# Bucketed attention and two MLPs: six key tiles of values in one run, and single steps of scores and turns

## The diff under test

From pair 1 on, the step is a whole head: two tiles of scores, a turn, all six key tiles of the values of the pair before, a turn, and then four times one tile of scores and one turn. The lists of VectorE, ScalarE and GpSimd are set in a new order to go with it. What every instruction computes, the buffers and the semaphores stay as they were. Pair 0 is untouched.

```diff
 # TensorE
-            def two_tiles(i, j):
-                u, t = divmod(j, TILES)
-                h, n = 2 * i + u, 2 * TILES * i + j
-                scores(h, i, u, n, j, t)
-                scores(h, i, u, n + 1, j + 1, t + 1)
-                if j == 0 and i + 1 < PAIRS:
+            def head(i, u):
+                h, n, j = 2 * i + u, TILES * (2 * i + u), TILES * u
+                scores(h, i, u, n, j, 0)
+                scores(h, i, u, n + 1, j + 1, 1)
+                turn_probs(n - 3)
+                if u == 0 and i + 1 < PAIRS:
                     project(i + 1, 0)
                     project(i + 1, 1)
-                turn_probs(n - 3)
-                if i >= 1:
-                    weigh(i - 1, u, WEIGH_AT[t])
+                weigh(i - 1, u, tuple(range(TILES)))
                 turn_probs(n - 2)
+                for t in range(2, TILES):
+                    scores(h, i, u, n + t, j + t, t)
+                    turn_probs(n + t - 3)
 # ScalarE
-            def two_tiles(i, j):
...
-                if t == 0 and h >= 3:
-                    upper_x(h - 3)
-                if n > 2 * TILES:
+            def head(i, u):
+                h, n, j = 2 * i + u, TILES * (2 * i + u), TILES * u
+                if h > 2:
                     take_turned(n - 4)
+                    exponentials(n - 1, j - 1)
+                exponentials(n, j)
+                take_turned(n - 3)
+                exponentials(n + 1, j + 1)
...
+                upper_x(h - 2)
+                for t in range(2, TILES - 1):
+                    take_turned(n + t - 4)
+                    exponentials(n + t, j + t)
+                take_turned(n + 1)
...
-                take_turned(n - 3)
-                exponentials(n, j)
-                exponentials(n + 1, j + 1)
 # VectorE
-            def two_tiles(i, j):
...
-                invert(n - 1, j - 1)
-                clamp(n, j)
-                if t == 0 and h >= 3:
+            def head(i, u):
...
+                if h >= 3:
                     lower_x(h - 3)
+                clamp(n, j)
                 clamp(n + 1, j + 1)
+                invert(n - 1, j - 1)
                 take_turned(n - 3)
                 invert(n, j)
...
+                if h + 2 < NHEAD:
+                    split_lo(h + 2)
+                invert(n + 1, j + 1)
                 take_turned(n - 2)
+                for t in range(2, TILES):
+                    clamp(n + t, j + t)
+                    if t > 2:
+                        invert(n + t - 1, j + t - 1)
+                    take_turned(n + t - 3)
```

More of the change, by code:

```diff
@@ L53, in bucket_attention_and_two_mlps @@
     SCALE = float(D) ** -0.5
-    WEIGH_AT = {0: (0, 1), 2: (2, 3), 4: (4, 5)}
-    SPLIT_AT = 2
     SETS = 3
@@ L59, in bucket_attention_and_two_mlps @@
     EARLY_PAIR = PAIRS - 1 - EARLY_SLOTS
-    EARLY_AT = (4, 6)
     QC = 1.0 + 1e-6
@@ L243, in bucket_attention_and_two_mlps, with early_slot @@
         first_halves = (slice(0, HALF), slice(HALF, SEQ))
[L245 to L249, removed]
+        def early_slot(i):
+            return i - EARLY_PAIR if EARLY_PAIR <= i < EARLY_PAIR + EARLY_SLOTS else None
         def output_complete(engine, passes, d):
@@ L425, in split_weights @@
                                             slots[f][:, j, 0, :].bitcast(F32), ALU.subtract).then_inc(w_lo_made, 1)
[L427 to L436, removed]
+            for n in range(NTILE):
+                i, j = divmod(n, 2 * TILES)
+                u, t = divmod(j, TILES)
+                normalise(n, j)
+                if t == 1 and early_slot(i) is not None:
+                    split_weights(0, early_slot(i), (u,))
             for f in range(EARLY_SLOTS, FT):
@@ L488, in split_weights @@
                     nc.scalar.activation(slots[f][:, j, 0, :], w_raw[j][:, :], ACT.Copy).then_inc(w_hi_made, 1)
-            def two_tiles(i, j):
-                h, n = 2 * i + j // TILES, 2 * TILES * i + j
-                t = j % TILES
-                if t == 0 and h >= 3:
-                    upper_x(h - 3)
-                if n > 2 * TILES:
-                    take_turned(n - 4)
-                if n == 2 * TILES:
+            def head(i, u):
+                h, n, j = 2 * i + u, TILES * (2 * i + u), TILES * u
+                if h > 2:
+                    take_turned(n - 4)
+                    exponentials(n - 1, j - 1)
+                exponentials(n, j)
+                take_turned(n - 3)
+                exponentials(n + 1, j + 1)
+                if h == 2:
                     split_hi(3)
-                if t == SPLIT_AT and h + 2 < NHEAD:
+                if h + 2 < NHEAD:
                     split_hi(h + 2)
-                take_turned(n - 3)
-                exponentials(n, j)
-                exponentials(n + 1, j + 1)
-                if early_half(i, j):
-                    f, half = early_half(i, j)
-                    split_weights(0, f, (half,))
+                if early_slot(i) is not None:
+                    split_weights(0, early_slot(i), (u,))
+                upper_x(h - 2)
[3 more added lines that the diff above has]
+                take_turned(n + 1)
             def first_tile(n):
@@ L527, in _ @@
             for i in range(1, PAIRS):
-                for j in range(0, 2 * TILES, 2):
-                    two_tiles(i, j)
+                for u in range(2):
+                    head(i, u)
             act.wait_ge(poly_in, 32)
@@ L579, in _ @@
             take_turned(NTILE - 4)
-            upper_x(2 * PAIRS - 3)
+            exponentials(NTILE - 1, NTILE - 1)
             take_turned(NTILE - 3)
@@ L698, in lower_x @@
                                         ALU.subtract).then_inc(x_ready, 1)
-            def two_tiles(i, j):
-                h, n = 2 * i + j // TILES, 2 * TILES * i + j
-                t = j % TILES
+            def head(i, u):
+                h, n, j = 2 * i + u, TILES * (2 * i + u), TILES * u
+                if h >= 3:
+                    lower_x(h - 3)
+                clamp(n, j)
+                clamp(n + 1, j + 1)
                 invert(n - 1, j - 1)
-                clamp(n, j)
-                if t == 0 and h >= 3:
-                    lower_x(h - 3)
-                clamp(n + 1, j + 1)
                 take_turned(n - 3)
                 invert(n, j)
-                if n == 2 * TILES:
+                if h == 2:
                     split_lo(3)
-                if j == 0 and i + 1 < PAIRS:
+                if u == 0 and i + 1 < PAIRS:
                     threshold(i + 1)
-                if t == SPLIT_AT and h + 2 < NHEAD:
+                if h + 2 < NHEAD:
                     split_lo(h + 2)
+                invert(n + 1, j + 1)
                 take_turned(n - 2)
+                for t in range(2, TILES):
[3 more added lines that the diff above has]
+                    take_turned(n + t - 3)
             def first_tile(n):
```

## What the kernel has to compute

```python
# attention: q, k, v are (2, 8, 768, 64), proj is (64, 6)
q_bits = einsum('bhsd,dk->bhsk', q, proj) > 0        # and k_bits alike
mask = q_bucket[:, :, :, None] == k_bucket[:, :, None, :]
scores = where(mask, (q @ k.T) / sqrt(64), -1e9)
attn = exp(scores - max); attn /= sum(attn) + 1e-9
x = (attn @ v) laid out as 1536 tokens x 512
# first MLP: 512 -> 2048 -> 512
h = x @ w_in
x = ((a0 + a1 h + a2 h^2 + a3 h^3) / (1 + |b0||h| + |b1| h^2 + 1e-6)) @ w_out
# second MLP, 512 -> 2048 -> 512
h = x @ w_in2
out = (h * clip(h + 3, 0, 6) / 6) @ w_out2
```

## The kernel as it stood

| what | number |
|---|---|
| time, median of 3 runs | 756.57 us (756.29 to 756.58) |
| span of the profiled execution | 754.7 us |
| TensorE matmul busy (PE) | 746.6 us, 99% |
| VectorE busy (DVE) | 481.5 us, 64% |
| ScalarE busy (ACT) | 433.7 us, 57% |
| GpSimd busy (POOL) | 179.1 us, 24% |
| mean granted TensorE clock | 0.999 of full speed |
| PE busy from 100 to 140 us, within the attention | 39.95 of 40 us |
| VectorE and ScalarE busy in the same stretch | 31.53 and 29.48 us |

### Profiler output for the unedited kernel

The page is one execution under the profiler, slowest core; times in us unless marked ns, Lnnn a source line. Parts: engine busy times, 40 slices in busy tenths (PEclk is TensorE's granted clock), DMA queues, the critical chain, the costliest instruction groups (busy, mean ns, idle before and its releaser), DMA issues.

```text
span 754.7 us, 10926 instructions
## 1 busy us (share of the span) xinstructions
PE 746.6 (99%) x3724; PEld 582.0 (77%) x3724; DVE 481.5 (64%) x897; ACT 433.7 (57%) x785; POOL 179.1 (24%) x176
## 2 busy tenths in 40 slices
PE   8999999999999999999999999999999999999997
PEld 4676666667667888888888888888888888888886
DVE  7977878878767888898889998832223222232223
ACT  6877678677667888776667998842221212121211
POOL 3544454555422444000000444420000000000000
PEclk9999999999999999999999999999999999999999
DMA  7564545543201333000000333310001000010001
GB/s 191 123 155 122 138 104 132 142 108 69 74 1 49 92 99 97 1 0 0 0 0 0 85 106 90 110 31 0 1 1 41 15 0 0 0 56 0 1 1 56
DMA packets 35002, 43.22 MB, mean 57 GB/s; under 512 B 4160, under 2 KB 23312, under 8 KB 34960
## 3 DMA queue, kind: packets, MB, share of 16 engines
q1 hardware_dynamic: 34640, 42.15, 20.5%
q10 hardware_dynamic: 320, 0.53, 0.3%
HBM read 26.61 MB, written 3.15 MB: 39 GB/s over the span
## 4 chain that ended last, share of the span: by engine, by line
PE 96%; DVE 3%; issue 0%; ACT 0%; DVEq 0%
PE y_ps L1029 35%; PE h_ps L954 12%; PE h_ps L956 12%; PE h_ps L955 12%; PE o_ps L934 9%; PE t_ps L916 8%; PE s_ps L906 4%; PE s_ps L902 4%; DVE probs L676 2%; PE p_ps L878 1%; PE o_ps L975 1%; PE p_ps L934 1%; DVE x_lo L697 1%; ACT probs L462 0%; DVE pt_first L691 0%
## 5 line engine op out<-in xcount | busy, mean ns | idle before, releaser
L783 DVE SCALAR_TENSOR_TENSOR t_abs<-t_abs,h_ps 128x512 f32<-128x512 f32 x48 | 33.0, 688 | 187.3 <-ACT t_abs L544 187.3
L954 PE MATMUL h_ps<-x_hi,slot 128*128 (+1 forms) x384 | 149.8, 390 | 0.0
L955 PE MATMUL h_ps<-x_lo,slot 128*128 (+1 forms) x384 | 149.4, 389 | 0.0
L956 PE MATMUL h_ps<-x_hi,slot 128*128 (+1 forms) x384 | 149.4, 389 | 0.0
L544 ACT ACTIVATE t_abs<-h_ps,three_col 128x512 f32<-128x512 f32 x48 | 33.1, 689 | 192.3 <-PE h_ps L956 192.1
L424 POOL TENSOR_TENSOR slot<-w_raw,slot 128x512 fp32r<-128x512 f32 x64 | 81.7, 1295 | 207.8 <-ACT slot L488 207.8
L1029 PE MATMUL y_ps<-g_hi,slot 128*128 128x512 f32 x384 | 126.1, 389 | 0.0
L417 POOL TENSOR_SCALAR probs<-probs,row_inv 128x768 f32<-128x768 f32 x96 | 94.2, 983 | 107.1 <-DVE row_inv L681 107.1
L1029 PE MATMUL y_ps<-slot,g_hi 128*128 128x512 f32 x384 | 118.2, 389 | 0.0
L676 DVE TENSOR_SCALAR_CACHE_REDUCE probs<-s_ps 128x768 f32<-128x768 f32 x96 | 91.7, 956 | 21.5 <-PE t_ps L916 18.7
L462 ACT ACTIVATE probs<-probs,least 128x768 f32<-128x768 f32 x96 | 89.5, 932 | 4.1 <-DVE probs L676 3.3
(11 more groups left out here) (85 smaller groups left out, 1103.9 us busy)
## 6 DMA issues: line engine op xcount, KB each, us to landing
w_raw<-in_moe_w_in SPq DMA_DIRECT2D x32, 256.0 KB, 2.7
w_raw<-in_moe_w_out SPq DMA_DIRECT2D x32, 256.0 KB, 2.7
raw<-in_q SPq DMA_DIRECT2D x16, 192.0 KB, 3.2
v_nat<-in_v SPq DMA_DIRECT2D x16, 192.0 KB, 3.5
raw<-in_k SPq DMA_DIRECT2D x15, 192.0 KB, 3.8
k_main<-q_main SPq DMA_DIRECT2D x15, 192.0 KB, 2.6
k_cross<-q_main SPq DMA_DIRECT2D x15, 192.0 KB, 3.0
k_cross<-q_cross SPq DMA_DIRECT2D x15, 192.0 KB, 2.5
```

The source lines that it names most:

```text
L954: mm(h_ps[b][:, :], w_hi, x_hi[:, kt, cols], start=(kt == 0), stop=False)
L955: mm(h_ps[b][:, :], w_hi, x_lo[:, kt, cols], start=False, stop=False)
L956: last = mm(h_ps[b][:, :], w_lo, x_hi[:, kt, cols], start=False, stop=(kt == KT - 1))
```

## Forecast, written ahead of the run

TensorE was taken to bound the kernel in pairs 1 to 7. Two waits of 1.18 us a head (2.36 us) less 0.3 us saved give 2.06 us, over 14 heads 29 us more: 785 us, between 768 and 793.

## On the chip

Run time went up by 3.8%.

The changed kernel takes 785.12 us (median of 4 runs, 784.79 to 785.50) against 756.49 us before (median of 4 runs, 756.29 to 756.58; the table above has three of them): a ratio of 1.0377, with a 95% interval of 1.0363 to 1.0392, so 28.6 us more. The span of the profiled execution is 783.4 us, where it was 754.7.

A forecast was written before the change was run, and what follows sets the result against it.

The forecast's parts named there:

- What bounds the kernel there: In pairs 1 to 7, TensorE bounds the kernel; the end moves by whatever it does less and every new wait.
- Two waits a head: In the single steps, turns of n and n+2 wait for ScalarE's copies, each pause letting the next through: 2.36 us a head.
- The size of a wait: From scores to turn in the single steps: a 2.62 us chain, 1.44 us of TensorE work meanwhile, so 1.18 us idle.
- The saving: At the edges of the runs of values, one run a head instead of three: 0.3 us a head, about 4 us.
- Both terms: Per head in pairs 1 to 7: 2.36 us of waits added and 0.3 us saved at the runs of values.
- The way to the other side: In the single steps, VectorE and ScalarE catch up, copies never late, only the saving left: 752.5 us; held unlikely, faster 0.06.

## Afterwards

### Why the prediction was right

**The main cause.** The kernel became slower by 28.6 us because, in the single steps (one tile of scores, one turn), ScalarE's list has the copy of a turn behind the exponential of scores that were only just made, and the turn after needs the bank that this copy empties. Shown: with these copies alone moved ahead of the exponentials, all else as changed, the kernel took 749.5 us instead of 785.1, and the 28 waits of TensorE for ScalarE's copies were gone. With the first of a head's copies alone moved ahead, 14 waits and 765.9 us were left.

**What bounds the kernel there.** It was held that TensorE bounds pairs 1 to 7 and that every gap on it moves the end. That was right. The projection comes once a pair; in the kernel before:

```profile
84.58 0.85 PE L878 MATMUL p_ps<-raw,proj_pair 128*32 128x384 f32 x8
...
111.65 0.85 PE L878 MATMUL p_ps<-raw,proj_pair 128*32 128x384 f32 x8
```

In the kernel after:

```profile
93.75 0.85 PE L878 MATMUL p_ps<-raw,proj_pair 128*32 128x384 f32 x8
...
124.89 0.85 PE L878 MATMUL p_ps<-raw,proj_pair 128*32 128x384 f32 x8
```

From one to the next TensorE took 27.07 us before and 31.14 after: 4.07 us a pair, and 7 pairs make 28.5 us.

**Two waits a head.** With n the first tile of a head, the turns of n and n+2 were to wait, each pause letting the turn behind it through. That was right in number and place, and the argument was borne out both ways: every second turn waited, and when the copy that the turn of n waits for was moved ahead alone, the one wait left in a head was on the turn of n+1. What made this foreseeable is that each engine runs its list in order: the Trainium skill, "PSUM — Partial Sum Buffer", section "Engine vs sequencer instructions", has the queues of ScalarE, VectorE and GpSimdE as strict FIFO. The trace agrees: for the turn of 99.98 us in the kernel after, ScalarE stood idle until the exponential at 101.18 and copied only at 102.11, while with the copy put first it began to copy 0.53 us after a turn had started (101.88 to 102.41).

**The size of a wait.** Too small. The forecast had 2.62 us for the chain from scores to turn, less 1.44 us of TensorE's own work, so 1.18 us lost. In the trace of the kernel after, the chain is 0.20 us to the clamp, 1.00 to the exponential, 0.93 to the copy and 0.62 to the turn, 2.75 us: the copy's own duration is 0.47, and the 0.15 us from its end to the start of the turn was left out. TensorE did 1.36 us of work meanwhile, so 1.39 us were lost in that step. On average over the 28, copies late against copies early, a pause cost 1.32 us by the profiled executions (spans of 783.4 and 746.5 us) and 1.27 us by the medians (785.12 and 749.50 us). The 1.23 us that the trace gives as a wait count from the recorded end of the last matmul before it.

**The saving.** Too small as well. The forecast had 0.3 us a head for two runs of values less, counting their edges. By its own words, 0.1 us at each end of two runs, that would be 0.4 us, and the forecast 784; in the trace the start of a run costs 0.05 us more than a pass within it (108.00 to 108.37 us before, against 0.32), so 0.3 us is what the edges come to. With the waits gone, a pair takes 25.86 us instead of 27.07, 0.6 us a head:

```profile
83.11 0.85 PE L878 MATMUL p_ps<-raw,proj_pair 128*32 128x384 f32 x8
...
108.97 0.85 PE L878 MATMUL p_ps<-raw,proj_pair 128*32 128x384 f32 x8
```

That is the profiled execution, the fastest of four; by the medians (756.43 and 749.50 us) it is 0.5 us a head. Left out was that a turn ahead of a run of values takes 0.75 us (107.25 to 108.00 before) and one between single tiles of scores 0.57 to 0.63, and that in the kernel before the values waited for VectorE to read the result bank, 4 times and 0.7 us in all by the trace. How the saving splits between these was not measured by a run.

**The sum.** Both terms were too small by about the same. By the profiled executions the waits were 2.64 us a head where 2.36 stood, and the saving 0.6 where 0.3 stood; by the medians, 2.54 and 0.5. So the forecast of 785 us came out at 785.1 partly by cancellation. The mechanism and the number of waits carried it; the match to a tenth was luck.

**The way to the other side.** It was held that the time would fall, to 752.5 us, only if the copies never came late, and that this was unlikely because the order within ScalarE binds each copy to scores made after the run of values. With that order changed the time did fall, to 749.5 us: the regrouping was worth 7 us, and the order of one engine's list turned that into a loss of 28.6.

### What to carry to other kernels

When work is regrouped on the engine that bounds a kernel, write down for every wait what the releasing engine has ahead of it in its own list, up to the instruction that waits for the bounding engine again, and add up that loop; here it is four terms, and the profile before gave all but the 0.15 us between the copy and the turn. An engine with 55% busy time, as ScalarE here, can hold up everything if the piece that frees a buffer stands behind a piece that has to wait: put what is ready first ahead of what is ready later. Gaps of one size that repeat need not mean too few buffers: the Trainium skill, "Perfetto Trace Analysis", section "Optimization Strategy", says that such bubbles can mean that the buffers are too few, but here 28 gaps of 1.23 us vanished with the same buffers and another order. Whether a second bank for each half of a turn would have cured them too was not tried.

### What the runs showed of the hardware that was not expected

In the kernel after, from the end of ScalarE's copy (102.11 + 0.47 us) to the start of the turn that waited for it (102.73) 0.15 us pass; in the chain from scores to turn that is 5%, and over 28 waits 4 us. The granted clock stayed at 1.00, the level of 2.4 GHz, from 100 to 140 us, a stretch with gaps, in which TensorE was busy for 32.64 of 40 us.
